# The gated layer of a mixed kernel begins in halves and in another order, with the sum of squares in token rows

### What does this kernel compute?

```python
def reference(q, k, v, moe, moe2):
    q_pool = q.reshape(B, H, S // 2, 2, D).mean(axis=3)
    x = softmax(q_pool @ k.T / sqrt(D)) @ v             # (B*S/2, H*D) = (2304, 512)
    logits = x @ phi                                    # 32 slots
    slot_input = softmax(logits, axis=0).T @ x          # (32, 512)
    slot_out[e] = relu(slot_input[e] @ w1[e]) @ w2[e]   # 8 experts, 4 slots each
    x = softmax(logits, axis=1) @ slot_out              # (2304, 512)
    rms = sqrt(mean(x * x, axis=-1) + 1e-6)
    xn = x / rms * rms_g
    g = xn @ w_gate                                     # 512 -> 1536
    return (silu(g) * (xn @ w_val)) @ w_out             # 1536 -> 512
```

### What was edited?

The transposes of `comb` move to a later step of the second expert group, with one product whose result nobody reads behind them; two other such fillers go. The slot outputs are copied in two halves. The mean of squares is formed in token rows: `comb_t` is the stationary operand and `gram` the moving one, VectorE multiplies by `comb` and sums, in two parts; ten small matmuls go. VectorE does all five prescales (GpSimd did three). The order of shares, transposes, gates and pieces changes; the silu table is loaded ahead of the first high half. The first piece for the value (k = 4) has 128 columns, its other 256 go separately. The first step of the first chunk runs in two halves of 256 tokens. w_out comes in four loads (2, 2, 4 and 4 tiles) in place of three.

```diff
...
@@ -1384,19 +1383,19 @@
     def tiles_of(n):
         return width_of(n) // P
 
-    STACK_ORDER = (0, 1, 4, 5, 2, 3, 6, 7)
-
-    def stack_place(k):
-        return STACK_ORDER.index(k)
 
     def k_of(n, f):
         return NFT * n + f
 
-    PIECES_BY_DVE = (0, 4, 3)
-
-    def pieces_out(place):
-        by_dve = sum(k in PIECES_BY_DVE for k in STACK_ORDER[:place + 1])
-        return by_dve, place + 1 - by_dve
+    LOW_BLOCKS = ((slice(0, QW),), (slice(0, P), slice(P, QW)))
+
+    def cols_of(k):
+
+        return slice(0, P) if k == 4 else slice(0, QW)
+
+    def pieces_out(k):
+
+        return (k + 1) // 2, k // 2 + 1
 
     o_rows = out.rearrange("(b s) d -> b s d", b=B)
 
...
@@ -1435,8 +1434,8 @@
             if c == 1:
                 sp.wait_ge(w1_used, KT + 2)
             sp.dma_start(w_gv[:, 1, c, :], val_v[c]).then_inc(val_in[c], 16)
-        for n in range(3):
-            sp.dma_start(wo_raw[:, 4 * n:4 * n + 4, :], wo_v[:, 4 * n:4 * n + 4, :]).then_inc(wo_in[n], 16)
+        for n, (a, b) in enumerate(WO_LOADS):
+            sp.dma_start(wo_raw[:, a:b, :], wo_v[:, a:b, :]).then_inc(wo_in[n], 16)
 
         o_full = o_rows[:, 0:NF * P, :].rearrange("b (p i) d -> p b (i d)", i=NF)
...
@@ -1454,12 +1453,8 @@
         att.tensor(pe, lambda: drain_tensor(pe))
         slots_tensor(pe)
 
-        def keep_clock(tiles):
-            pe.wait_ge(cb_out, 1)
-            for n in range(0, tiles, 4):
-                w = min(4, tiles - n)
-                nc.tensor.matmul(tb2[:, 0, 0:P * w], ident[:], hid_t[:, 0:w, :].rearrange("p f q -> p (f q)"),
-                                 start=True, stop=True)
+        def keep_clock():
+            nc.tensor.matmul(banks[:, 2, :], ident[:], hid_t[:, 0:4, :].rearrange("p f q -> p (f q)"), start=True, stop=True)
 
         def group_transposes():
             pe.wait_ge(row_step, 5)
@@ -1470,10 +1465,11 @@
             last.then_inc(cb_ready, 1)
 
         def slot_transposes(g):
-            pe.wait_ge(o_out, g + 1)
             if g:
                 pe.wait_ge(st_out, g)
             for c in range(KT):
+                if c % 2 == 0:
+                    pe.wait_ge(o_out, 2 * g + c // 2 + 1)
                 last = nc.tensor.transpose(st_ps[:, P * c:P * c + P], so_sb[:, P * c:P * c + P], ident[:])
             last.then_inc(st_ready, 1)
...
@@ -1522,8 +1518,9 @@
                 if f % 4 == 0:
                     pe.wait_ge(t_out, 2 * g + f // 4 + 1)
                 if g and f % 2 == 0:
-                    if f == 2:
+                    if f == FC - 2:
                         group_transposes()
+                        keep_clock()
                     pe.wait_ge(w2_in[f // 2], 64)
                 for r in range(4):
                     if g:
@@ -1536,7 +1533,6 @@
                                             w, start=(f == 0), stop=(f == FC - 1),
                                             tile_position=(0, 32 * r))
             last.then_inc(o_ready, 1)
-        keep_clock(2)
         slot_transposes(NG - 1)
 
         def share(m, c):
@@ -1552,15 +1548,15 @@
             m, j = SHARES[k]
             if j == 0:
                 pe.wait_ge(share_lo, m + 1)
-            if stack_place(k) >= 2:
-                by_dve, by_act = pieces_out(stack_place(k) - 2)
-                pe.wait_ge(wl_out_v, by_dve)
-                if by_act:
-                    pe.wait_ge(wl_out_a, by_act)
-            nc.tensor.matmul(tb3[:, k % 2, 0:QW], spread[:, 0, j].rearrange("p a s -> p (a s)"),
-                             w_hi[:, m, :], start=True, stop=False)
-            nc.tensor.matmul(tb3[:, k % 2, 0:QW], spread[:, 1, j].rearrange("p a s -> p (a s)"),
-                             w_lo[:, m, :], start=False, stop=True).then_inc(wl_ready, 1)
+            if k >= 2:
+                pe.wait_ge(wl_out_v if k % 2 else wl_out_a, k // 2)
+            cols = cols_of(k)
+            stacked_matmuls(tb3[:, k % 2, cols], j, m, cols).then_inc(wl_ready, 1)
+
+        def stacked_matmuls(cells, j, m, cols):
+            nc.tensor.matmul(cells, spread[:, 0, j].rearrange("p a s -> p (a s)"), w_hi[:, m, cols], start=True, stop=False)
+            return nc.tensor.matmul(cells, spread[:, 1, j].rearrange("p a s -> p (a s)"), w_lo[:, m, cols],
+                                    start=False, stop=True)
 
         def gate(n, f):
             k = NFT * n + f
...
@@ -1586,41 +1581,42 @@
         share(0, 0)
         pe.wait_ge(gram_step, 1)
         pe.wait_ge(cb_out, 1)
-        nc.tensor.matmul(yt_ps[:, 0, :], gram[:], comb_t[:, 0:N], start=True, stop=True)
-        nc.tensor.matmul(yt_ps[:, 1, 0:TAIL], gram[:], comb_t[:, N:SQ], start=True, stop=True).then_inc(yt_ready, 1)
+        for bank, tiles in SQ_PARTS:
+            for m, i in enumerate(tiles):
+                rows = P if i < NF else TAIL
+                last = nc.tensor.matmul(banks[0:rows, bank, P * m:P * m + P], comb_t[:, P * i:P * i + rows], gram[:],
+                                        start=True, stop=True)
+            last.then_inc(yt_ready, 1)
         share(0, 1)
-        pe.wait_ge(product_done, 1)
-        for i in range(NI):
-            last = nc.tensor.matmul(sq_ps[:, B * i:B * i + B], product[:, P * i:P * i + P], row_group[:],
-                                    start=True, stop=True)
-        last.then_inc(sq_ready, 1)
         share(0, 2)
         share(0, 3)
         share_transposes(pe, 0)
-        pe.wait_ge(mean_done, 1)
+        share(1, 0)
         share_transposes(pe, 1)
-        share(1, 0)
         stack_share(0)
         stack_share(1)
+        share(1, 1)
+        pe.wait_ge(wl_out_a, 1)
+        gate(0, 0)
         share_transposes(pe, 2)
-        share(1, 1)
-        pe.wait_ge(wl_out_v, 1)
-        gate(0, 0)
+        stack_share(2)
+        share(1, 2)
+        share(1, 3)
         share_transposes(pe, 3)
-        share(1, 2)
         pe.wait_ge(comb_low, 3)
         gate(0, 1)
+        stack_share(3)
         share_transposes(pe, 4)
-        share(1, 3)
         stack_share(4)
+        pe.wait_ge(share_lo, 3)
+        stacked_matmuls(banks[:, 5, 0:QW - P], 0, 1, slice(P, QW)).then_inc(wl_ready_rest, 1)
         stack_share(5)
-        pe.wait_ge(wl_out_v, 2)
+        pe.wait_ge(wl_out_a, 3)
         pe.wait_ge(comb_low, CHUNKS)
         value(0, 0)
-        stack_share(2)
-        stack_share(3)
+        stack_share(6)
+        pe.wait_ge(wl_out_rest, 1)
         value(0, 1)
-        stack_share(6)
         stack_share(7)
 
         for n in range(CHUNKS):
...
@@ -1633,9 +1629,13 @@
                     value(n + 1, f + 2 - NFT)
                 if n == 0:
                     pe.wait_ge(wo_split_lo, f + 1)
-                pe.wait_ge(lo_done, NFT * n + f + 1)
+                if k_of(n, f):
+                    pe.wait_ge(lo_done, NFT * n + f + 1)
+                else:
+                    pe.wait_ge(first_lo, 1)
                 for t in range(tiles_of(n)):
                     if k_of(n, f) == 0 and t >= 2:
+                        pe.wait_ge(lo_done, 1)
                         by_dve, by_act = pieces_out(4 + t)
                         pe.wait_ge(wl_out_v, by_dve)
                         pe.wait_ge(wl_out_a, by_act)
...
             act.wait_ge(o_ready, g + 1)
-            nc.scalar.copy(so_sb[:, 0:512], o_ps[:, :]).then_inc(o_out, 1)
+            for half in range(2):
+                cols = slice(2 * P * half, 2 * P * half + 2 * P)
+                nc.scalar.copy(so_sb[:, cols], o_ps[:, cols]).then_inc(o_out, 1)
 
         nc.scalar.activation(warm[:, 0:1], ident[:, 0:1], ACT.Sqrt)
 
...
@@ -1694,18 +1698,21 @@
 
         act.wait_ge(mean_done, 1)
         nc.scalar.activation(tok_b[:], tok_b[:], ACT.Sqrt, bias=eps[:, 0:1]).then_inc(root, 1)
+        nc.scalar.activation(warm[:, 1:2], ident[:, 0:1], ACT.Silu)
         high_half(0)
         shares_high(act, 0)
-        nc.scalar.activation(warm[:, 1:2], ident[:, 0:1], ACT.Silu)
+        share_out(0)
         shares_high(act, 1)
-        share_out(1)
+        act.wait_ge(gate_ready, 1)
+        for cols, done in zip(HALVES, (first_silu, silu_done)):
+            nc.scalar.activation(silu[:, 0, cols], gv_ps[:, 0, 0, cols], ACT.Silu).then_inc(done, 1)
         shares_high(act, 2)
-        gate_silu(0)
+        share_out(2)
         shares_high(act, 3)
         shares_high(act, 4)
+        gate_silu(1)
         high_half(1)
-        share_out(5)
-        share_out(2)
+        share_out(4)
 
         def halves_free(n, f):
 
...
@@ -1733,14 +1740,17 @@
             width = width_of(n)
             for f in range(NFT):
                 k = NFT * n + f
-                if k >= 1:
+                if k >= 2:
                     gate_silu(k)
-                act.wait_ge(hid_done, k + 1)
-                halves_free(n, f)
-                nc.scalar.copy(h_hi[:, f % 3, 0:width], hid2[:, f % 2, 0:width]).then_inc(hi_done, 1)
                 if k == 0:
```

(129 more changed lines are left out.)

### What did one profiled run look like?

One profiled execution on the slowest core, in us unless ns is written; L12 is line 12 of the kernel. 1 busy time (PEld: TensorE's weight loads), 2 busy tenths in 40 slices (PEclk: granted clock), 3 DMA queues, 4 the chain that ended last, 5 costly groups with the idle time before them and its releaser, 6 DMA issues.

```text
span 793.6 us, 16115 instructions
## 1 busy us (share of the span) xinstructions
PE 776.6 (98%) x5251; PEld 579.7 (73%) x5251; DVE 466.3 (59%) x901; ACT 462.7 (58%) x872; POOL 182.5 (23%) x244
## 2 busy tenths in 40 slices
PE   7999999999999999999999999999988999999998
PEld 6777777777777777777777777667324788888886
DVE  6767667666676666766666666655414545454443
ACT  5667676766767666766666676653104644343433
POOL 5351431513315233152241421000003420000000
PEclk9999999999999999999999999999999999999999
DMA  8539856374473643736538335948999001010101
GB/s 227 131 80 278 215 120 159 81 178 99 109 174 76 166 109 99 184 78 155 119 89 207 69 82 127 344 158 344 347 412 381 4 1 54 0 54 1 54 40 40
DMA packets 77942, 112.01 MB, mean 141 GB/s; under 512 B 45392, under 2 KB 47440, under 8 KB 76368
## 3 DMA queue, kind: packets, MB, share of 16 engines
q1 hardware_dynamic: 77744, 111.24, 49.1%
q10 hardware_dynamic: 160, 0.26, 0.1%
HBM read 71.37 MB, written 4.72 MB: 96 GB/s over the span
## 4 chain that ended last, share of the span: by engine, by line
PE 90%; DMA 3%; POOL 2%; SPq 2%; DVE 1%; issue 1%; ACT 0%; POOLq 0%; DVEq 0%
PE banks L521 23%; PE banks L584 20%; PE banks L617 19%; PE banks L1647 18%; DMA weights<-in_moe_w 2%; PE banks L1571 2%; PE banks L1575 2%; PE banks L1535 1%; PE banks L1075 1%; PE banks L1497 1%; DMA q_in<-in_q 1%; PE banks L1115 1%; PE banks L1094 1%; PE banks L1545 0%; SPq L322 0%
## 5 line engine op out<-in xcount | busy, mean ns | idle before, releaser
L584 PE MATMUL banks<-k_stack,q_stack 128*128 128x384 f32 x960 | 274.2, 375 | 3.3 <-DVE q_stack L801 2.4
L772 ACT COPY pt<-banks 128x384 f32<-128x384 f32 x288 | 138.5, 481 | 152.6 <-PE banks L521 152.5
L521 PE MATMUL banks<-ident,probs 128*128 128x128 f32 x1296 | 219.5, 278 | 0.4 <-ACT probs L744 0.3
L521 PEld LDWEIGHTS banks<-ident,probs 128*128 128x128 f32 x1296 | 156.4, 140 | 67.7 <-issue 41.9
L744 ACT ACTIVATE probs<-banks,neg_max 128x1152 f32<-128x1152 f32 x144 | 176.1, 1223 | 7.7 <-DVE neg_max L841 3.3
L617 PE MATMUL banks<-pt,v_in 128*64 128x320 f32 (+1 forms) x1152 | 167.3, 417 | 0.9 <-ACT o_t L759 0.9
L584 PEld LDWEIGHTS banks<-k_stack,q_stack 128*128 128x128 f32 x960 | 147.1, 191 | 4.6 <-issue 2.1
L837 DVE TENSOR_REDUCE row_max<-banks 128x1 f32<-128x384 f32 x144 | 80.1, 556 | 117.3 <-PE banks L584 115.7
L830 DVE TENSOR_REDUCE row_max<-banks 128x1 f32<-128x768 f32 x144 | 136.6, 948 | 1.7 <-PE banks L584 1.1
L617 PEld LDWEIGHTS banks<-pt,v_in 128*64 128x64 f32 x1152 | 72.1, 136 | 58.2 <-issue 25.9
L892 DVE COPY pt<-banks 128x384 f32<-128x384 f32 x144 | 80.3, 557 | 37.3 <-PE banks L521 34.7
(11 more groups left out here) (191 smaller groups left out, 659.4 us busy)
## 6 DMA issues: line engine op xcount, KB each, us to landing
weights<-in_moe_w SPq DMA_DIRECT2D x7, 2048.0 KB, 10.1
v_in<-in_v SPq DMA_DIRECT2D x16, 576.0 KB, 4.0
k_in<-in_k SPq DMA_DIRECT2D x30, 288.0 KB, 4.9
k_stack<-k_hi SPq DMA_DIRECT2D x30, 288.0 KB, 3.6
k_stack<-k_lo SPq DMA_DIRECT2D x30, 288.0 KB, 3.5
q_in<-in_q SPq DMA_DIRECT2D x14, 512.0 KB, 4.8
slots_of_four<-in_moe_w SPq DMA_DIRECT2D x12, 512.0 KB, 12.3
q_stack<-q_hi SPq DMA_DIRECT2D x30, 144.0 KB, 3.3
```

What stands on the lines that cost most here:

```text
L521: last = nc.tensor.transpose(tbank[:, bank, cols], src, ident[0:rows, 0:rows])
L584: last = nc.tensor.matmul(scores[:, bank, 0:CH], q_stack[at.par][:, h, order, cols], k_stack[at.par][:, h, keys], start=(x == 0), stop=(x ...
L772: nc.scalar.copy(pt_out(at, e), pt_from(at, e)).then_inc(out_by_act, 1)
```

### How fast was the old version?

| what | value |
|---|---|
| median of three runs | 793.98 us |
| profiled execution, its own time | 795.8 us |
| its span | 793.6 us |
| TensorE busy, whole span | 98% |
| TensorE busy, 588 to 594 us | 3.40 of 6.00 us |
| TensorE busy, 594 to 600 / 600 to 605 us | 5.91 of 6.00 / 4.64 of 5.00 us |
| TensorE busy, 605 to 610 / 610 to 615 us | 4.11 / 3.81 of 5.00 us |
| TensorE busy, 615 to 620 / 620 to 625 us | 4.62 / 5.00 of 5.00 us |
| granted TensorE clock, 594 to 600 us / elsewhere from 588 us on | 0.72 / 1.00 |
| DMA rate, 588 to 605 us / 610 to 615 us | 415 to 418 / 310 GB/s |
| last share product with w_val (line 1545) | starts at 612.24 us |
| sixteen products of line 1535 at 584.63 us | 1.92 us |
| two prescales on VectorE from 603.99 us, three on GpSimd from 604.04 us | 2.15 us and 4.00 us together |

### What did the forecast say?

TensorE is busy without a gap from about 618 us, so the end moves with the first output product. Gains of 0.75 + 0.8 + 0.8 - 0.6, about 1.8 us, gave 792.1 us, 8 times in 10 between 790.9 and 793.8.

### Did it help?

New time over old: 0.998, so close to no change.

The changed kernel takes 792.28 us, median of 20 runs (791.54 to 795.64), against 793.83 us (792.24 to 796.48, 20 runs) for the kernel before: a ratio of 0.998 with a 95% interval of 0.9971 to 0.9989, 1.55 us less. Timed once more beside the later experiments it took 792.06 us (12 runs) against 793.72 us (35 runs), ratio 0.9974 (0.9958 to 0.9989).

What follows compares the result with a forecast made beforehand.

Steps and rivals of the forecast that it cites:

- The clock: Last expert load: transposes and one filler in TensorE's wait may keep its clock, 1.2 us, absorbed by the last value load.
- The middle: Last value load to high half of the value shares: high half at 612.4 us against 613.15 us, 0.75 us gained.
- The squares: Mean of squares: two parts of product and sum on VectorE replace ten small matmuls, 0.7 us less.
- The slot outputs copied in halves: Behind the last weight load: copying the slot outputs in halves gives 0.2 us.
- The end: High half to first output product: 128-column piece saves about 0.8 us, halves 0.8 us, extra VectorE copies take back 0.6 us.
- The prescales: All five on VectorE, at about 0.67 us each with GpSimd quiet, just fit ahead of the end of the chain.
- The rival: TensorE at half clock between 613 and 618 us, with VectorE's longer queue, costs 3 us: 795.1 us; slower by over 0.2%: 0.08.

### Why was the prediction right?

The prediction was 792.1 us, with a range of 790.9 to 793.8 us; 792.28 us was measured. The forecast time was right, but one term of its sum was not there as booked: an earlier high half of the value shares was to bring 0.75 us whatever TensorE's clock did, and at equal clock it brought 0.04 us. That the total fits all the same is partly luck: the end of the chain gave 1.20 us where 1.0 us was booked, and the clock took part in the rest, by a share that is not settled.

**Main cause.** The kernel is faster because the chain from the high half of the value shares to the first output product is shorter, and, probably, because TensorE's clock no longer falls behind the last expert load in part of the executions. The first is shown by two profiles at full clock throughout and by taking it back; the second is shown in one profile of the old order only, and in the median it is not clear of the noise. In the old order with only the transposes and the filler moved, 23.51 us passed from the first product behind the last expert load to the first output product; in the changed kernel 22.27 us. Of these 1.24 us the stretch up to the high half gives 0.04 us (18.30 and 18.26 us), and the stretch behind it 1.20 us (5.21 and 4.01 us): 0.43 us up to the hidden product, where the piece of 128 columns stands, and 0.77 us behind it, by the halves. With both taken back the kernel took 793.82 us, ratio 1.0001 (0.999 to 1.0013), and the gain was gone. With the halves alone taken back it took 793.29 us, and 2.20 us in place of 1.45 us passed from hidden product to output product. The halves need the new order: put alone into the kernel before they left its 2.2 us from hidden product to output product as they were, since TensorE had other products queued in front until 618.5 us, while the first low half was ready at 617.85 us.

**The clock.** The prediction said that the transposes and a filler product, put into the wait for the last expert load, may keep the clock and give 1.2 us, but that the last value load absorbs it. The profile before has 3.14 us for sixteen products that take 1.92 us in the kernel after: the granted clock was 0.52 from 594 to 596 us, that is 1.2 GHz against 2.4 GHz, after a wait of 2.60 us. Put alone into the kernel before, the moved transposes took 1.34 us from the path of one execution, but only 0.5 us from the median (793.20 against 793.72 us, ratio 0.9988, 0.9974 to 1.0003). A likely reason, not shown, is that the clock doesn't fall there in every execution: in the changed kernel with the old placing of transposes and fillers the load came earlier, the wait was 1.25 us, and the clock held. How much of such a fall the load would take up in the new order no run shows, since the clock did not fall there in any of its seven profiles. An estimate: in the two profiles of the changed kernel TensorE waited 0.23 and 0.64 us for the last value load, and a delay larger than that wait comes through, so of 1.22 us some 0.6 us or more would have reached the end. But another fall replaces this one. In four of seven profiles of kernels in the new order TensorE went to half clock between 611 and 617 us, behind a wait of 1.66 to 1.93 us for the low half of the value shares; in the changed kernel this cost 1.06 us in one profile and did not happen in the other; in the other three it cost about 0.2, 0.7 and 1.05 us. None of the three profiles in the old order, with 1.19 us of wait there, shows it. The executions, sorted by mean granted clock (70 of the kernel before, 32 of the changed one):

| | executions at 0.999 or more | their mean | executions below | their mean |
|---|---|---|---|---|
| before | 32 | 793.04 us | 38 | 794.90 us |
| after | 15 | 792.15 us | 17 | 792.67 us |

About the same share of executions is under 0.999 as before, but they are 0.5 us slower than the others and not 1.9 us. At full clock the gain is 0.9 us (1.24 us by the two profiles), in the others 2.2 us. This does not price a fall by itself. The mean covers the whole execution, and the clock fell elsewhere too, between 5 and 15 us in the profiles with prescales back on GpSimd and with both end parts taken back, and at 789 us, behind TensorE's last product, where it costs nothing, in the second profile of the changed kernel. And in the old order a fall went with a late load (2.60 and 2.75 us of wait), so the 1.9 us can hold the late load as well; the traces give 1.22 to 1.34 us for that fall. The Trainium skill, "TensorE: Matmul & The Clock Gate", section "What's actually happening", says that the monitor that grants the clock looks at recent activity and runs free of the kernel; the runs agree, since the changed kernel fell to half clock in one profiled execution and not in the other, behind the same wait of 1.66 us.

**The middle, the step that failed.** The prediction walked the high half of the value shares to 612.4 us against 613.15 us and booked 0.75 us for it, whether or not the clock was kept behind the last expert load, as the last value load would absorb that. With the clock at full level in both orders there is no such gain: the high half comes 18.26 us behind the last expert load in place of 18.30 us, 0.04 us. Against the trace before, with its fall, the same stretch is 1.38 us shorter (19.64 us there). So the gain hung on the clock, and not on the order. The last share product does come earlier, and meets its load as predicted (the load landed at 609.80 us, the product began at 609.85 us; the estimate was 608.7 us, and the load was issued 1.2 us later in this execution). But the transposes and copies of the last two chunks and the second silu, which the new order puts between it and the high half, take the stretch to 3.20 us in place of 0.91 us, which eats all of the 2.3 us. The prediction had this work in its walk, at 3.7 us (608.7 to 612.4 us); what it compared the walk with was a chain that contained 1.22 us of half clock.

**The squares.** The prediction gave 0.7 us for the sum in token rows. It is 0.46 us from the Gram matrix to the mean (3.55 against 4.01 us). Taken back in the changed kernel it moved the first output product by 0.16 us; most of the rest went into the wait for the last value load, 0.23 us in the changed kernel and none with the squares back. The slot outputs copied in halves, 0.2 us predicted, gave 0.15 us (4.04 against 4.19 us from the first product behind the last expert load to the Gram matrix, both at full clock).

**The end.** The prediction gave 0.8 us to the low half, share product and copy in 128 columns, 0.8 us to the halves, and took off 0.6 us for the rest copy and one more piece in front of the hidden product. Measured: 0.43 us for the first and the last together (0.2 us was booked) and 0.77 us for the halves, in sum 1.20 us where 1.0 us was booked.

**The prescales.** They were predicted to fit on VectorE at 0.67 us each with GpSimd quiet. They took 0.65 to 0.69 us, and the last three ended about 1 us or more before TensorE's transposes of them began. With three on GpSimd again VectorE's two took 2.15 us instead of 1.29 us; in that profile the last share product still waited 0.73 us for its load.

**The rival** was that TensorE would go to half clock between 613 and 618 us and cost 3 us. It does, between 611 and 617 us in four of the seven profiles of the new order, but costs 0.2 to 1.06 us, so it takes part of the gain and not more.

Not settled: how the 1.6 us between the mean times (794.05 and 792.43 us over the executions of the table) split exactly. The piece of 128 columns and the new order were not taken back alone. The single parts, taken back one at a time, lost 0.5 us (squares), 0.8 us (prescales), 1.0 us (fillers) and 1.5 us (both end parts) in the median, more in sum than the gain, with intervals of about 1 us to each side; the traces bear out the last and 0.16 us of the squares; the clock was kept behind the load with the fillers back, so nothing there shows their share.

### What carries over to other kernels?

Before a walk along the path is compared with the trace, take out of the trace what happened in that execution alone: a fall of TensorE's clock inside the compared stretch looked here like 0.75 us of gain from a new order. An earlier producer was worth nothing here, where the consumer's engine had been given other work to do first; count what stands between the two in the new queue. Before splitting a step in halves, ask whether the engine that takes the first half is free by then: the split gave 0.75 us in the new order and nothing in the old one.

### What did the runs show of the hardware?

The time of one kernel varied by 3 to 5.6 us over 12 to 35 executions, and the landing of a load varied by nearly as much. The first product behind the last expert load began between 591.35 and 594.79 us in profiles whose work up to there was the same, both ends in the same kernel, with the DMA engines full from 588 us on. From the profile before to the first one after, this landing moved 1.28 us later and the first output product 1.30 us earlier, so behind the landing 2.58 us had gone: 1.34 us as in the kernel with only transposes and filler moved, and 1.24 us by the rest of the change.

A wait of 1.66 us on TensorE was followed by half clock in some executions and by full clock in others, with the same products around it. In front of the last expert load, waits of 1.24 and 1.25 us were followed by full clock in all five profiles that had them, 2.60 and 2.75 us by half clock in both.
